# The sum of w_out's blocks by eight accumulating DMAs, in place of sixteen additions on GpSimd

## The chip, the cores and the metric

The kernel runs on one core of a Trainium2 chip. The metric is the device time of one execution in microseconds, taken as the median of three runs. Its engines are TensorE (PE; PEld is its weight load), VectorE (DVE), ScalarE (ACT), GpSimd (POOL) and SyncE (SP), which only issues DMAs here.

## What is computed

Everything is float32. A channel attention is followed by two feed-forward layers.

```python
# q, k, v: (1, 6016, 256)
qn = q / (norm(q, axis=1) + 1e-6);  kn = k / (norm(k, axis=1) + 1e-6)
a  = softmax(kn^T @ qn / tau, axis=-1)             # 256 x 256
x  = v @ a                                         # 6016 x 256
# layer 1: w_in (256, 2048), w_out (2048, 256), scalars s and b
h  = x @ w_in
x  = (s * max(h, 0)**2 + b) @ w_out
# layer 2: w_in, w_out of the same shapes, alpha (2048,)
h  = x @ w_in
out = (max(h, 0) + alpha * min(h, 0)) @ w_out
```

The scalar b of layer 1 adds b times the sum of w_out's rows to each output row. The kernel keeps it apart: it needs the column sums of layer 1's w_out, 256 numbers, before the first output tile of that layer is taken out of PSUM.

## The kernel before

**Runs and steps.** The tokens are cut into 6 pairs of tiles (512 tokens a tile, 448 in the last pair). Layer 1 is runs 0 to 5 and layer 2 is runs 6 to 11, one run for each pair. A run has 8 steps, and a step takes two of the 16 blocks of 128 hidden units. Inside a step the 2 x 2 block product (tokens by hidden units) is made by seven products in Strassen's manner (A11, S2, S3, S1, A12, A22, S4), and then the four result blocks C11, C12, C21, C22 are projected by w_out. Every float32 operand is split into a high part and a low part, and each product is three matmuls: L448 (high by high), L449 and L450.

**The split of labour.** TensorE makes the products (`product`, into the banks hab and hcd) and the projections (`project`, into acc). ACT copies out of PSUM (L683) and makes the high parts g_hi (L713); DVE adds to the block sums (L920), applies the gate (L931) and makes the low parts g_lo (L941). Each engine's program is an order written out by hand, and the engines wait for one another by semaphores. TensorE can't start the product S3 of a step before ACT's u2 copy, and can't start S1 and S4 before DVE's block sums.

**The prologue and the first run.** Up to about 57 us the kernel loads q and k, makes the attention matrix and multiplies it with w_in (`w1_block`, L557, copied by ACT in `w1_copy`, L616), so that v can be multiplied with the result. DVE makes the Strassen sums of the tokens (`x_sums`: L870, L872, L873, L875) and of the weights (`merge`: L850 to L852), and low parts of the weights (`w0_low`, L901) that the first products wait for. Step 2 of run 0 has one more merge on DVE, four instructions long. In steps 2 to 5, ACT and not DVE gates the block C22.

**w_out of layer 1.** SP loads it in eight pieces of 128 x 2 x 256 (256 KB), piece i holding rows of block i and of block i + 8, into two alternating buffers wo_raw (`load_wo`, L340). ACT makes the high part (L674), DVE the low part (`wo_low`, L908), one piece a step. GpSimd adds the two halves of each piece to wsum, 128 x 256 (`add_wsum`, L423): sixteen additions, each behind the one before. Piece i is loaded when DVE has split piece i - 2 and GpSimd has added it. At step 7 of run 0, TensorE waits for all sixteen additions and multiplies wsum by a column of ones (L510), which gives the column sums; DVE scales them to bias2. GpSimd has nothing else to do between its set-up and layer 2's weights.

Of the kernel before, what the change touches and what calls it, by code (L numbers as in the profile page):

```python
# [11 lines left out]
P = 128  # L12
# [71 lines left out]
def build(nc, q, k, v, tau, moe_w_in, moe_w_out, moe_s, moe_b, moe2_w_in, moe2_w_out, moe2_alpha, out):  # L84
# [14 lines left out]
    with ExitStack() as ctx:  # L99
# [7 lines left out]
        def at(name, offset, shape, dt):  # L107
            return nc.alloc_sbuf_tensor_at(name, [P] + shape, dt, offset=arena + offset)
# [20 lines left out]
        wo_raw = at("wo_raw", 194 * K, [2, 2, C], F32)  # L129
        ident = at("ident", 202 * K, [P], F32)  # L130
        ones = at("ones", 202 * K + 512, [P], F32)
        wsum = at("wsum", 203 * K, [C], F32)
        col = at("col", 204 * K, [64], F32)
        alph = at("alph", 204 * K + 256, [NF], F32)
        sign = at("sign", 204 * K + 320, [NF], F32)
# [166 lines left out]
        @block.sync  # L302
        def _(sp):
            def load_chunk(i):
                slot, r = i % RAW, ROWS_OF[i]
                wait(sp, squares_done, i - RAW + 1)
                wait(sp, qk_used, i - RAW + 1)
                for a, rows in enumerate((q_rows, k_rows)):
                    sp.dma_start(qk_raw[:, slot, a, 0:r, :], rows[:, ROW_AT[i]:ROW_AT[i] + r, :])\
                        .then_inc(qk_loaded[slot], 16)  # L310

            def load_v(pair, t):
                js = width(pair) // SQ
                src = v_squares(pair, t)
                dst, loaded = (v_first, v_first_loaded) if (pair, t) == (0, 1) else (v_raw, v_loaded)
                if pair > 0:
                    wait(sp, v_turned, 2 * CB * pair + CB * t)
                for g in range(G):
                    sp.dma_start(dst[g * SQ:(g + 1) * SQ, 0:js * CB, :], src[g]).then_inc(loaded, 16)

            def store_x2(run):
                w = width(run)
                for i, s in enumerate(X_ORDER):
                    sp.wait_ge(out_split, PROD * run + i + 1)
                    for part, x in enumerate((x_hi, x_lo)):
                        sp.dma_start(x2_dram[run, s, part, :, 0:w], f32(x[run % 2][:, s, 0:w])).then_inc(x2_stored, 16)

            def load_x(run):
                w = width(run)
                sp.wait_ge(x2_stored, 16 * 2 * PROD * min(run - 1, PAIRS))  # L330
                sp.wait_ge(m3_done, STEPS * (run - 1))
                for s in X_ORDER:
                    for part, x in enumerate((x_hi, x_lo)):
                        sp.dma_start(f32(x[run % 2][:, s, 0:w]), x2_dram[run - PAIRS, s, part, :, 0:w]).then_inc(x_loaded[run % 2], 16)

            def load_wo(i):
                wait(sp, wo_split, i - 1)
                if i >= 2:
                    sp.wait_ge(wsum_added, 2 * (i - 1))
                sp.dma_start(wo_raw[:, i % 2, :, :], wo_rows[0][i]).then_inc(wo_loaded[i % 2], 16)  # L340

            def store_y(run, t, gs=range(G)):
                sp.wait_ge(y_turned, 4 * (run - PAIRS) + y_order(run).index((t, CB - 2 if run < RUNS - 1 and t else CB - 1)) + 1)
                dst = out_squares(run - PAIRS, t)
                js = width(run) // SQ
                for g in gs:
                    sp.dma_start(dst[g], y_sq[g * SQ:(g + 1) * SQ, t, 0:js * CB, :]).then_inc(y_stored, 16)

            for i in range(CHUNKS):
                load_chunk(i)  # L350
            load_v(0, 0)
            load_v(0, 1)
            for b in range(CB):
                sp.dma_start(win[:, :, b, :], moe_w_in[b * P:(b + 1) * P, :].rearrange("p (q c) -> p q c", c=WQ))\
                    .then_inc(win_loaded, 16)
            load_wo(0)
            load_wo(1)
            for run in range(PAIRS):
                if run + 1 < PAIRS:
                    load_v(run + 1, 0)  # L360
                if run == 0:
                    for i in range(2, STEPS - 2):
                        load_wo(i)
                if run > 0:
                    store_x2(run - 1)
                if run + 1 < PAIRS:
                    load_v(run + 1, 1)
                if run == 0:
                    for i in range(STEPS - 2, STEPS):
                        load_wo(i)  # L370
            load_x(PAIRS)
            store_x2(PAIRS - 1)
            load_x(PAIRS + 1)
            for run in range(PAIRS + 1, RUNS):
                if run + 1 < RUNS:
                    load_x(run + 1)
                for t in range(2):
                    store_y(run - 1, t)
            store_y(RUNS - 1, 0)
            store_y(RUNS - 1, 1, range(0, G, 2))  # L380
            sp.wait_ge(y_stored, 16 * G * 2 * PAIRS)


        @block.gpsimd
        def _(pool):
            links = [0]

            def link(ins):
                links[0] += 1
                ins.then_inc(pool_chain, 1)  # L390
                pool.wait_ge(pool_chain, links[0])

            def load_w2(j):

                pool.wait_ge(m3_done, SWAP + j + 1)
                raw = ws_raw[:, j, :, :]
                pool.dma_start(raw[:, A11:S4 + 1:S4 - A11, :], w2_blocks[0, j]).then_inc(w2_loaded, 16)
                pool.dma_start(raw[:, A12:A22 + 1, :], w2_blocks[1, j]).then_inc(w2_loaded, 16)

            def load_wo2(j):  # L400

                for blk in range(4):
                    pool.wait_ge(used[blk], SWAP + j + 1)
                wait(pool, wo2_loaded, 16 * j)
                pool.dma_start(wo_pair(wo2_raw, j), wo_rows[1][j]).then_inc(wo2_loaded, 16)

            def merge(j):

                pool.wait_ge(w2_loaded, 32 * (j + 1))
                if j == 0:  # L410
                    pool.wait_ge(out_split, PROD * (PAIRS - 2) + 4)
                raw = [ws_raw[:, j, s, :] for s in range(PROD)]
                pool.tensor_tensor(raw[S3], raw[S4], raw[A11], ALU.subtract)
                link(pool.tensor_tensor(raw[S1], raw[S4], raw[A22], ALU.add))
                link(pool.tensor_tensor(raw[S2], raw[S1], raw[A11], ALU.subtract))
                pool.tensor_tensor(raw[S4], raw[A12], raw[S2], ALU.subtract).then_inc(s2_ready, 1)

            def add_wsum(i):
                pool.wait_ge(wo_loaded[i % 2], 16 * (i // 2 + 1))
                for h in range(2):  # L420
                    if i + h > 0:
                        pool.wait_ge(wsum_added, 2 * i + h)
                    pool.tensor_tensor(wsum[:], wsum[:], wo_raw[:, i % 2, h, :], ALU.add).then_inc(wsum_added, 1)  # L423

            pool.memset(ones[:], 1.0).then_inc(consts_ready, 1)
            for n, x in enumerate((tau, moe_s, moe_b)):
                pool.dma_start(scal_row[0:1, n:n + 1], x.rearrange("(a n) -> a n", a=1)).then_inc(small_loaded, 16)
            pool.dma_start(alpha_row[0:NF, :], moe2_alpha.rearrange("(f p) -> f p", p=P)).then_inc(small_loaded, 16)
            pool.memset(ident[:], 0.0).then_inc(consts_ready, 1)
            pool.memset(wsum[:], 0.0).then_inc(consts_ready, 1)  # L430
            pool.memset(tiny, 1e-30).then_inc(consts_ready, 1)
            pool.wait_ge(consts_ready, 4)
            pool.affine_select(out=ident[:], in_=ident[:], compare_op=ALU.not_equal, fill=1.0, base=0,
                               pattern=[[-1, P]], channel_multiplier=1).then_inc(consts_ready, 1)
            for i in range(STEPS):
                add_wsum(i)
            for j in range(STEPS):
                load_w2(j)
                if j > 0:
                    load_wo2(j - 1)  # L440
                merge(j)
            load_wo2(STEPS - 1)
# [3 lines left out]
        def _(pe):  # L446
# [44 lines left out]
            def step(run, j):  # L491
# [13 lines left out]
                    w1_block(4)  # L505
                if n == STEPS - 1:
                    pe.wait_ge(c21_read, STEPS - 1)
                    pe.wait_ge(wsum_added, 2 * STEPS)
                    for b in range(CB):
                        mm = pe.matmul(colsum_ps[:, b:b + 1], wsum[:, b * P:(b + 1) * P], ones[:, 0:1],  # L510
                                       start=True, stop=True)
                    mm.then_inc(colsum_ready, 1)
                pe.wait_ge(s1_done, n + 1)
                product(run, j, S2, a, False, False).then_inc(m6_done, 1)
# [637 lines left out]
```

## Time and profile before

| | us |
|---|---|
| median of 3 runs | 1041.67 (1041.46 to 1041.93) |
| the profiled execution | 1040.73 |
| its span, first to last instruction | 1038.9 |
| TensorE busy | 1027.5, 99% |
| VectorE busy | 852.6, 82% |
| ScalarE busy | 615.2, 59% |
| GpSimd busy | 57.3, 6% |

The profile is of one execution. The span leaves out 1.8 us around the first and the last instruction. Durations in the trace overlap where instructions are pipelined, for matmuls above all: one lasts 0.39 us by its row, and the next one starts 0.23 us after it. Such a delay is read from the starts of two neighbours. TensorE's granted clock is 0.998 of full speed over the span.

### The profile page before, as it was taken

How to read it: one execution, taken by the hardware profiler on the slowest of the kernel's cores; microseconds unless marked ns; L12 is line 12 of the kernel's file. 1: busy time of each engine (PE TensorE's matmuls, PEld its weight loads, DVE VectorE, ACT ScalarE, POOL GpSimd, SP SyncE). 2: the span in 40 equal slices, each digit the busy share in tenths (PEclk: the TensorE clock that was granted, in tenths of full speed). 3: DMA queues.
4: the chain of work that ended last, by engine and by line, in shares of the span. 5: the costliest groups of instructions: out<-in, count | busy, mean ns of one | idle time of the engine just before them, and what ended most of it. 6: DMA issues, size and time to landing. Idle time of an engine off the chain costs nothing.

```text
span 1038.9 us, 13267 instructions
## 1 busy us (share of the span) xinstructions
PE 1027.5 (99%) x4575; PEld 857.0 (82%) x4575; DVE 852.6 (82%) x1279; ACT 615.2 (59%) x1027; POOL 57.3 (6%) x85
## 2 busy tenths in 40 slices
PE   9999999999999999999999999999999999999996
PEld 7867788888888888888998888888888888888996
DVE  6889888888898888788998888777768777877875
ACT  5577766557566656566676665455545455455552
POOL 1011200000000000000651000000000000000000
PEclk9999999999999999999999999999999999999999
DMA  9910302302302310400641606004103203200202
GB/s 352 270 26 29 64 1 96 88 1 82 89 14 77 86 19 23 138 1 31 228 158 49 221 28 178 6 1 153 30 1 142 41 1 125 41 1 0 42 0 36
DMA packets 131139, 77.03 MB, mean 74 GB/s; under 512 B 101616, under 2 KB 107776, under 8 KB 131072
## 3 DMA queue, kind: packets, MB, share of 16 engines
q1 hardware_dynamic: 127712, 71.75, 23.2%
q0 software_dynamic: 1536, 4.20, 1.4%
q8 instruction: 36, 0.59, 0.2%
q10 hardware_dynamic: 1824, 0.23, 0.1%
q14 instruction: 31, 0.25, 0.1%
HBM read 48.44 MB, written 27.72 MB: 73 GB/s over the span
## 4 chain that ended last, share of the span: by engine, by line
PE 95%; DVE 3%; ACT 1%; issue 1%; DMA 0%; SPq 0%; DVEq 0%; ACTq 0%
PE acc L448 16%; PE acc L450 16%; PE acc L449 16%; PE hab L448 8%; PE hab L449 8%; PE hab L450 8%; PE hcd L448 6%; PE hcd L450 6%; PE hcd L449 6%; PE acc L537 3%; PE acc L557 0%; DVE g_lo L941 0%; DVE cb L920 0%; DMA qk_raw<-in_k_dram 0%; DVE cb L931 0%
## 5 line engine op out<-in xcount | busy, mean ns | idle before, releaser
L713 ACT ACTIVATE g_hi<-cb 128x512 fp32r<-128x512 f32 (+1 forms) x384 | 233.9, 620 | 199.4 <-DVE cb L935 123.5
L448 PE MATMUL acc<-g_hi,wo_hi 128*128 128x512 f32 (+1 forms) x768 | 296.1, 385 | 0.3 <-DVE g_lo L941 0.3
L449 PE MATMUL acc<-g_lo,wo_hi 128*128 128x512 f32 (+1 forms) x768 | 295.9, 385 | 0.0
L450 PE MATMUL acc<-g_hi,wo_lo 128*128 128x512 f32 (+1 forms) x768 | 295.9, 385 | 0.0
L941 DVE TENSOR_TENSOR g_lo<-cb,g_hi 128x512 fp32r<-128x512 f32 (+1 forms) x384 | 248.8, 689 | 41.4 <-ACT g_hi L713 39.2
L448 PEld LDWEIGHTS acc<-g_hi,wo_hi 128*128 128x128 f32 x768 | 144.2, 188 | 27.3 <-DVE g_lo L941 0.6
L450 PEld LDWEIGHTS acc<-g_hi,wo_lo 128*128 128x128 f32 x768 | 144.2, 188 | 27.0
L449 PEld LDWEIGHTS acc<-g_lo,wo_hi 128*128 128x128 f32 x768 | 144.2, 188 | 26.8
L935 DVE SCALAR_TENSOR_TENSOR cb<-cb,alph 128x512 f32<-128x512 f32 (+1 forms) x192 | 142.1, 740 | 20.8 <-ACT cb L683 14.7
L448 PE MATMUL hab<-x_hi,ws_hi 128*128 128x512 f32 (+1 forms) x384 | 150.6, 392 | 0.5 <-ACT u L683 0.4
L449 PE MATMUL hab<-x_lo,ws_hi 128*128 128x512 f32 (+1 forms) x384 | 148.1, 386 | 0.0
L450 PE MATMUL hab<-x_hi,ws_lo 128*128 128x512 f32 (+1 forms) x384 | 148.0, 385 | 0.0
L448 PE MATMUL hcd<-x_hi,ws_hi 128*128 128x512 f32 (+1 forms) x288 | 111.4, 387 | 1.2 <-DVE ws_lo L901 0.8
L923 DVE SCALAR_TENSOR_TENSOR cb<-hcd,sign,u 128x512 f32<-128x512 f32 (+1 forms) x96 | 70.4, 734 | 51.1 <-issue 51.1
L450 PE MATMUL hcd<-x_hi,ws_lo 128*128 128x512 f32 (+1 forms) x288 | 111.0, 385 | 0.0
L449 PE MATMUL hcd<-x_lo,ws_hi 128*128 128x512 f32 (+1 forms) x288 | 110.9, 385 | 0.0
L931 DVE SCALAR_TENSOR_TENSOR cb<-cb 128x512 f32<-128x512 f32 (+1 forms) x140 | 97.1, 693 | 4.8
L920 DVE TENSOR_TENSOR cb<-hcd,u 128x512 f32<-128x512 f32 (+1 forms) x96 | 65.0, 677 | 37.5 <-issue 22.5
L683 ACT ACTIVATE u<-hab,sign 128x512 f32<-128x512 f32 (+1 forms) x96 | 64.6, 673 | 50.9 <-PE hab L450 50.8
L683 ACT ACTIVATE u<-hab 128x512 f32<-128x512 f32 (+1 forms) x96 | 56.2, 585 | 56.5 <-PE hab L450 56.5
L448 PEld LDWEIGHTS hab<-x_hi,ws_hi 128*128 128x128 f32 x384 | 72.1, 188 | 18.0 <-ACT u L683 2.8
L449 PEld LDWEIGHTS hab<-x_lo,ws_hi 128*128 128x128 f32 x384 | 72.1, 188 | 13.7 <-issue 1.0
(117 smaller groups left out, 963.4 us busy)
## 6 DMA issues: line engine op xcount, KB each, us to landing
x_dram<-x_hi SPq DMA_DIRECT2D x35, 256.0 KB, 2.3
x_dram<-x_lo SPq DMA_DIRECT2D x35, 256.0 KB, 2.6
x_hi<-x_dram SPq DMA_DIRECT2D x35, 256.0 KB, 4.9
x_lo<-x_dram SPq DMA_DIRECT2D x35, 256.0 KB, 5.2
out_dram<-y_sq SPq DMA_DIRECT2D x40, 128.0 KB, 2.8
qk_raw<-in_q_dram SPq DMA_DIRECT2D x9, 512.0 KB, 11.2
qk_raw<-in_k_dram SPq DMA_DIRECT2D x9, 512.0 KB, 12.4
v_raw<-in_v_dram SPq DMA_DIRECT2D x36, 128.0 KB, 3.5
```

Of the source, the lines that this page charges most:

```text
L448: pe.matmul(dst, w_hi, m_hi, start=start, stop=False, skip_group_check=True)
L449: pe.matmul(dst, w_hi, m_lo, start=False, stop=False, skip_group_check=True)
L450: return pe.matmul(dst, w_lo, m_hi, start=False, stop=stop, skip_group_check=True)
L537: mm = pe.matmul(s_acc[:, m, 0:C], qk_raw[:, i % RAW, 1, r, m * P:(m + 1) * P], qk_raw[:, i % RAW, 0, r, :], start=(i == 0 and r == 0), st ...
L683: sc.activation(dst[:, 0:w], h_a[n % 2][:, 0:w], ACT.Copy, scale=scale).then_inc(done, 1)
L713: sc.activation(g_hi[:, blk, 0:w], cb[:, blk, 0:w], ACT.Copy).then_inc(g_hi_done[blk], 1)
L920: ve.tensor_tensor(out_, bank[:, 0:w], part[:, 0:w], ALU.add).then_inc(sum_done[blk], 1)
L923: ve.scalar_tensor_tensor(out=out_, in0=bank[:, 0:w], scalar=sign[:, f:f + 1], in1=part[:, 0:w], op0=ALU.mult, op1=ALU.add).then_inc(sum_d ...
L931: ve.scalar_tensor_tensor(out=c, in0=c, scalar=0.0, in1=c, op0=ALU.max, op1=ALU.mult)\
L935: ve.scalar_tensor_tensor(out=c, in0=c, scalar=alph[:, f:f + 1], in1=c, op0=ALU.mult, op1=ALU.max)\
L941: ve.tensor_tensor(g_lo[:, blk, 0:w], cb[:, blk, 0:w], f32(g_hi[:, blk, 0:w]), ALU.subtract)\
```

## The change

GpSimd no longer adds. It issues eight DMAs that read the pieces of w_out from DRAM a second time and add them to wsum in SBUF, each issued when the one before has landed, and the first one when SP's second piece has landed. The buffer wsum grows from 256 to 512 columns, as both halves of a piece keep their place in it, and lies at another address. TensorE adds the halves: for each block of 128 columns it makes two matmuls that accumulate in PSUM, four calls in place of two. SP's `load_wo` no longer waits for the additions.

```diff
-        wsum = at("wsum", 203 * K, [C], F32)
+        wsum = at("wsum", 205 * K, [2, C], F32)
...
             def load_wo(i):
                 wait(sp, wo_split, i - 1)
-                if i >= 2:
-                    sp.wait_ge(wsum_added, 2 * (i - 1))
                 sp.dma_start(wo_raw[:, i % 2, :, :], wo_rows[0][i]).then_inc(wo_loaded[i % 2], 16)
...
             def add_wsum(i):
-                pool.wait_ge(wo_loaded[i % 2], 16 * (i // 2 + 1))
-                for h in range(2):
-                    if i + h > 0:
-                        pool.wait_ge(wsum_added, 2 * i + h)
-                    pool.tensor_tensor(wsum[:], wsum[:], wo_raw[:, i % 2, h, :], ALU.add).then_inc(wsum_added, 1)
+
+                wait(pool, wsum_added, 16 * i)
+                pool.dma_start(wsum[:], wo_rows[0][i], accum_op=ALU.add).then_inc(wsum_added, 16)
...
+            pool.wait_ge(wo_loaded[1], 16)
             for i in range(STEPS):
                 add_wsum(i)
...
                 if n == STEPS - 1:
                     pe.wait_ge(c21_read, STEPS - 1)
-                    pe.wait_ge(wsum_added, 2 * STEPS)
+                    pe.wait_ge(wsum_added, 16 * STEPS)
                     for b in range(CB):
-                        mm = pe.matmul(colsum_ps[:, b:b + 1], wsum[:, b * P:(b + 1) * P], ones[:, 0:1],
-                                       start=True, stop=True)
+                        for h in range(2):
+                            mm = pe.matmul(colsum_ps[:, b:b + 1], wsum[:, h, b * P:(b + 1) * P], ones[:, 0:1],
+                                           start=h == 0, stop=h == 1)
                     mm.then_inc(colsum_ready, 1)
```

## Rows read from the trace of the kernel before

**Rows 1.** The page's busy times: engine, us, share of the span, instructions.

```profile
PE 1027.5 (99%) x4575; PEld 857.0 (82%) x4575; DVE 852.6 (82%) x1279; ACT 615.2 (59%) x1027; POOL 57.3 (6%) x85
```

**Rows 2.** Stretches: length, busy PE PEld DVE ACT POOL, clock, DMA share, GB/s.

```profile
80.00:90.00 10.00, 9.56 (x43) 7.62 (x42) 9.86 (x15) 4.76 (x9) 2.03 (x2) 1.00 0.10 28
...
150.00:200.00 50.00, 50.00 (x223) 41.40 (x222) 41.78 (x65) 32.59 (x57) 0.00 (x0) 1.00 0.27 85
```

**Rows 3.** Timeline of PE, 57 to 61 us: start, duration, instruction, [idle before <-releaser].

```profile
57.10 0.40 PE L450 MATMUL hab<-x_hi,ws_lo 128*128 128x512 f32 x1
58.29 0.47 PE L448 MATMUL hcd<-x_hi,ws_hi 128*128 128x512 f32 x1 [0.80 <-DVE ws_lo L901]
...
60.38 0.80 PE L448 MATMUL hab<-x_hi,ws_hi 128*128 128x512 f32 x1
```

**Rows 4.** Timeline of DVE, 57 to 60 us.

```profile
57.86 0.28 DVE L901 TENSOR_TENSOR ws_lo<-w_tmp,ws_hi 128x128 fp32r<-128x128 f32 x1
58.06 0.28 DVE L850 TENSOR_TENSOR w_tmp<-w_tmp 128x128 f32<-128x128 f32 x1
...
59.59 0.56 DVE L901 TENSOR_TENSOR ws_lo<-w_tmp,ws_hi 128x384 fp32r<-128x384 f32 x1 [0.59 <-ACT ws_hi L625]
```

**Rows 5.** Timeline of PE around 89 and 96 us.

```profile
88.92 0.39 PE L450 MATMUL hab<-x_hi,ws_lo 128*128 128x512 f32 x1
89.75 0.50 PE L448 MATMUL hcd<-x_hi,ws_hi 128*128 128x512 f32 x1 [0.44 <-DVE cb L920]
90.09 0.40 PE L449 MATMUL hcd<-x_lo,ws_hi 128*128 128x512 f32 x1
...
96.01 0.39 PE L450 MATMUL acc<-g_hi,wo_lo 128*128 128x512 f32 x1
96.84 0.50 PE L448 MATMUL hab<-x_hi,ws_hi 128*128 128x512 f32 x1 [0.44 <-ACT u L683]
```

**Rows 6.** Line L875, the last difference of x_sums: ns min/median/max, first and last start.

```profile
L875 DVE TENSOR_TENSOR xf<-xf x12: 617/683/1215, 53.7 to 561.5; 128x512 f32<-128x512 f32 x10, 128x448 f32<-128x448 f32 x2
```

**Rows 7.** Timeline of POOL: three of seven groups of additions, the next work.

```profile
50.21 4.13 POOL L423 TENSOR_TENSOR wsum<-wsum,wo_raw 128x256 f32<-128x256 f32 x4 [45.31 <-DMA wo_raw<-in_moe_w_out_dram]
...
83.18 2.11 POOL L423 TENSOR_TENSOR wsum<-wsum,wo_raw 128x256 f32<-128x256 f32 x2 [7.97 <-DMA wo_raw<-in_moe_w_out_dram]
93.03 1.88 POOL L423 TENSOR_TENSOR wsum<-wsum,wo_raw 128x256 f32<-128x256 f32 x2 [7.73 <-DMA wo_raw<-in_moe_w_out_dram]
...
480.58 0.76 POOL L397 DMA_DIRECT2D ws_raw<-in_moe_w_in_dram  x1 [353.09 <-PE hcd L450]
```

**Rows 8.** Timeline of DVE beside the pairs at 83 and 93 us.

```profile
83.47 2.98 DVE L941 TENSOR_TENSOR g_lo<-cb,g_hi 128x512 fp32r<-128x512 f32 x3
...
93.05 1.25 DVE L931 SCALAR_TENSOR_TENSOR cb<-cb 128x512 f32<-128x512 f32 x1
...
95.55 1.89 DVE L941 TENSOR_TENSOR g_lo<-cb,g_hi 128x512 fp32r<-128x512 f32 x3
```

**Rows 9.** Timeline of ACT, 55 to 58 us.

```profile
55.90 0.31 ACT L625 ACTIVATE ws_hi<-w_tmp 128x128 fp32r<-128x128 f32 x1
56.90 0.69 ACT L616 ACTIVATE w_tmp<-acc,col 128x512 f32<-128x512 f32 x1 [0.69 <-PE acc L557]
```

**Rows 10.** Tile wo_raw: GpSimd's issues in layer 2, landing of all its loads.

```profile
L405 POOL DMA_DIRECT2D wo_raw<-in_moe_w_out_dram x8: 722/723/724, 499.3 to 553.0; - x8
...
DMA to landing us min/median/max: 2.6/3.2/8.2
```

**Rows 11.** The chain that ended last, in order of time: the column sums.

```profile
136.14 0.34 PE hab L510 x4
```

**Rows 12.** Timeline of DVE beside GpSimd's first issues of layer 2.

```profile
481.02 0.62 DVE L931 SCALAR_TENSOR_TENSOR cb<-cb 128x448 f32<-128x448 f32 x1
...
482.55 0.62 DVE L931 SCALAR_TENSOR_TENSOR cb<-cb 128x448 f32<-128x448 f32 x1
```

**Rows 13.** Waits of SP's queue: in total, times, longest.

```profile
SPq L340 <- DVE wo_lo L908: 55.0, 5, 17.4
```

## The prediction

> **What bounds the kernel now.** I read the page first, then the table of stretches, then the timelines of TensorE (PE), VectorE (DVE) and ScalarE (ACT) over the first 140 us, where the changed lines run. TensorE is busy for 99% of the span [rows 1]. From 150 to 200 us it has no idle time, while from 80 to 90 us it has only 9.56 of 10 us [rows 2]. Where it flows, one matmul follows another every 0.22 to 0.23 us (50 us over 223 matmuls are 0.224) [rows 2]. So the end of the kernel is set by TensorE's order of matmuls, and a change counts only by a stall of TensorE that it adds or takes away. A stall taken away in the first 136 us should reach the end whole, since behind it TensorE has no gap in which to lose it again.
>
> The stalls are places where the start of the next matmul comes late by more than 0.23 us:
> - 57.10 to 58.29, 0.96 us too much. It waits for DVE's low half of weights (L901, 57.86 + 0.28) [rows 3, 4].
> - 88.92 to 89.75, 0.60 too much, and the next start, 90.09, another 0.11 late. It waits for DVE's L920 [rows 5].
> - 96.01 to 96.84, 0.60 too much and, if the restart costs the same, 0.11 more. It waits for ACT's L683 [rows 5], which stands in ACT's order behind a g_hi copy that waits for DVE's gate (L931).
>
> What the three have in common is GpSimd. While its additions run, DVE's instructions with two SBUF inputs are slow. The last of the four differences of x_sums, at 53.7, takes 1.215 us, where the median of its line is 0.683 [rows 6], beside GpSimd's four additions at 50.21 to 54.34 [rows 7]. Three g_lo at 83.47 take 2.98 us beside the pair at 83.18, and three without company take 1.89, so 1.09 us more [rows 7, 8]. The gate at 93.05 takes 1.25 instead of about 0.69, 0.56 more, beside the pair at 93.03 [rows 7, 8].
>
> **The change part by part.**
>
> *The sixteen additions go.* GpSimd's own time is worth nothing, as it is idle. What is worth something is DVE's.
>
> First stall. The four differences lose (1.22 - 0.68) x 4 = 2.1 us at most. DVE then would be ready for L901 well ahead, but its other input, ACT's second high half, ends at 55.90 + 0.31 = 56.21 [rows 9], so L901 could end near 56.6 and TensorE's 57.10 matmul is followed at 57.33: the 0.96 us is gone at that place. But the next product, hab at 60.38, waits for the third low half, which ends at 59.59 + 0.56 = 60.15 [rows 3, 4]. That one hangs on the merge at 58.06, which can't start before ACT's w1_copy(3) ends at 56.90 + 0.69 = 57.59 [rows 9], and this does not move, since ACT waits there for TensorE's own L557. So the merge starts 0.4 us earlier at best, 57.64, the low half ends at 59.74, and with the 0.15 us that TensorE took from the end of the first L901 (58.14) to its matmul (58.29) the product starts at 59.89 instead of 60.38. I take **0.49 us**. The bounds are 0, if some other link of this tight prologue holds, and 0.96 + 0.11 for a slow restart like the other's = 1.07.
>
> Second stall. DVE is busy for 9.86 of the 10 us from 80 to 90 [rows 2], so its lag is its own work. Of the seven groups of additions (three stand in [rows 7]) two pairs fall between 70 and 90 us, the one at 83.18 and one about 10 us ahead of it; I price both at 1.09 us. TensorE needs DVE's L920 0.60 us sooner, plus the 0.49 by which TensorE itself comes sooner: 1.09, against 2.18 on offer. Gone whole: **0.71 us**, with 0 below, if DVE is held by its inputs instead, and 0.71 above.
>
> Third stall. DVE's gate is 0.56 us shorter and everything ahead of it, from the second stall on, no longer lags. TensorE needs 0.60. I take **0.71 us**, between 0 and 0.71.
>
> The three later pairs meet a TensorE that hardly waits, and I give them nothing; another 0.3 us is the most that I can find there, in restarts like the 0.11.
>
> *The eight accumulating DMAs come.* The trace of before has no such DMA. The nearest rows are the eight plain loads of the same 256 KB issued by GpSimd: 0.72 us to issue each and 2.6 to 8.2 us, in the median 3.2, to land over both issuers [rows 10]. An accumulating one must read its destination as well. Lower bound of one turn (issue, landing, wait): 0.72 + 2.6 = 3.3 us. Upper bound: twice the slowest landing, 0.72 + 2 x 8.2 = 17.1. I take twice the median, 0.72 + 6.4 = 7.1 us, as the slow landing belonged to a queue full of q, k and win loads. They start when the second load of w_out has landed, near 50.2 us [rows 7], so they end at 50.2 + 8 x 7.1 = 107 us. TensorE asks for the sum at 136 [rows 11]. That cover is 85.8 us, 10.7 us for each of the eight; within it the DMAs cost **0**.
>
> They also read 2 MB from DRAM while the loads of w_out and v run. Those have steps of slack. Does issuing them slow DVE? Beside GpSimd's issue at 480.58 (0.76 us, the next one right behind it) DVE's L931 at 481.02 takes 0.62, and the next one, 482.55, without an issue beside it, takes 0.62 too [rows 7, 12]: nothing. The Trainium skill's page "SBUF — State Buffer", section "Who interferes with whom", says that a DVE instruction with two SBUF inputs contends with a GpSimd instruction that reads SBUF and not with one that only writes; the slowed instructions above agree with the first half. By its other rule, that VectorE in a two-port mode locks GpSimd out while it writes descriptors, an accumulating DMA's issue could be late by an instruction of DVE, about 0.7 us, well inside the cover.
>
> The rule that speaks against the change is in "Collectives: The Full Stack", section "The bandwidth ceiling: the fold count and why AG ≠ RS ≠ AR": an add in the DMA's path reads two sources and so runs at half the rate. No row here shows it. With the skill's factor the turn is the 7.1 us above and the sum is the same; without it, 3.9 us, and the sum is also the same.
>
> *load_wo loses its second wait.* SP waits for wo_split too, and that came last: the 55.0 us of idle time ahead of load_wo are put down to L908 in all five cases [rows 13]. Nothing moves, **0**. The buffer wsum is twice as wide, which lengthens one memset on GpSimd while the first loads are under way: **0**. The wait on wo_loaded[1] holds GpSimd, where the next work waits for TensorE until 480.58 us [rows 7].
>
> *Four more matmuls for the column sums.* Before, two calls show as four matmuls, and on the chain that ends last they are 0.34 us [rows 11]. Now there are four calls, so eight matmuls: **+0.34 us**, with the restart up to 0.45 and, if the added ones hide behind each other, no less than 0.2.
>
> Sum: 0.34 - 0.49 - 0.71 - 0.71 = -1.57 us. The profiled execution has a span of 1038.9 us and a time of 1040.73, 1.8 around it, and the median of the runs is 1041.67, 0.9 more. A shift of the span should shift the median alike: 1041.67 - 1.57 = **1040.1 us**, 0.15% less. A measurement here tells 0.2% from nothing, which is 2.1 us.
>
> **The rivals.**
>
> *All of it comes back.* The first stall whole (1.07), the other two (1.42) and 0.3 of restarts, less 0.34: -2.45, so 1039.2 us. For it: DVE is the releaser in the first two. Against: the ACT copy that doesn't move.
>
> *Nothing comes back.* The waits move to ACT or TensorE's own chain as DVE's go; only the matmuls stay: +0.34, 1042.0 us. For it: DVE and ACT are both close to TensorE there, ACT ends the third stall. Against: the stalls coincide with the slow DVE instructions, and later steps of the same shape have none (150 to 200 us) [rows 2].
>
> *The accumulating DMAs are late.* TensorE waits for wsum_added at step 7, in front of every later matmul. It decides from a turn of 10.7 us on, and costs 8 us for each microsecond above: a turn of 12 gives +10.4 and about 1050.5 us, the upper bound of 17.1 gives +51 and 1091. For it: they are in series, and nothing shows their price. Against: twice the median is 7.1.
>
> *The DMAs' issues take over the slowing of DVE*, so that the change does not free it: eight times 0.72 us, at other moments. It gives the time of the second rival. The row at 481.02 speaks against it [rows 12].
>
> **How the numbers follow.** The forecast (-1.0 to -2.0) 0.58, all of it back 0.20, nothing back (with the issues' slowing) 0.13, late DMAs 0.09. The range of 1039.0 to 1042.3 takes in the first three cases and leaves out the late DMAs and a little on either end, nearly 2 in 10. Faster by over 0.2% means below 1039.6: the full recovery and a bit of the forecast, 0.24. Slower means above 1043.8: the late DMAs, 0.08. The same: 0.68.
>
> **What would show it.** The stretch from 150 us on starts about 1.5 us earlier; L870 to L875 and g_lo fall back to 0.69; the starts of TensorE have no hole at 89 and 96 us; the first hole shrinks and its rest moves in front of the product at 60; the eight matmuls of the column sums take 0.7 us on the chain; POOL's eight DMAs are 4 to 8 us apart and end before 115 us. I am wrong if TensorE's first idle before the column sums is longer than 0.3 us, or if the holes stay where they are with DVE's instructions short.

## The result, and the profile after

The changed kernel takes 1038.77 us in the median of 9 runs (1038.03 to 1040.18), and the kernel before, run beside it, 1041.52 (1041.23 to 1042.42). The ratio is 0.9974, with a 95% interval of 0.9966 to 0.9982: 2.7 us faster, with 1.9 to 3.5 in the interval. The forecast was 1040.1, 1.6 us under 1041.67, with a range that ended at 1039.0. The profiled execution is the slowest of the nine, 1040.18 us with a span of 1038.4.

GpSimd's timeline after shows what took the place of [rows 7]:

```profile
50.68 1.26 POOL L419 DMA_DIRECT2D wsum<-in_moe_w_out_dram  x1 [45.40 <-DMA wo_raw<-in_moe_w_out_dram]
56.08 1.20 POOL L419 DMA_DIRECT2D wsum<-in_moe_w_out_dram  x1 [4.14 <-DMA wsum<-in_moe_w_out_dram]
...
86.44 1.20 POOL L419 DMA_DIRECT2D wsum<-in_moe_w_out_dram  x1 [4.31 <-DMA wsum<-in_moe_w_out_dram]
```

The view of the tile wsum gives how long they took from issue to landing:

```profile
DMA to landing us min/median/max: 4.3/4.5/5.8
```

An accumulating DMA of 256 KB costs 1.20 us to issue, where a plain one costs 0.72, and lands after 4.5 us in the median, where the plain loads of wo_raw, GpSimd's and SP's together, took 3.2 [rows 10]. From the first issue to the eighth are 35.8 us, 5.1 us a turn. The last has landed near 92 us, 42 us before TensorE asks.

VectorE has lost its slow instructions. From the view of line L873, which was L875 in [rows 6], and from its timeline, beside [rows 8]:

```profile
L873 DVE TENSOR_TENSOR xf<-xf x12: 617/684/685, 53.8 to 560.0; 128x512 f32<-128x512 f32 x10, 128x448 f32<-128x448 f32 x2
```

```profile
83.23 1.89 DVE L939 TENSOR_TENSOR g_lo<-cb,g_hi 128x512 fp32r<-128x512 f32 x3
```

The longest difference went from 1215 to 685 ns, and three g_lo from 2.98 to 1.89 us. In the stretch that answers to [rows 2], TensorE is now always busy while VectorE has time left, 8.84 us of 10 in place of 9.86:

```profile
80.00:90.00 10.00, 10.00 (x46) 8.29 (x45) 8.84 (x15) 6.34 (x12) 2.41 (x2) 1.00 0.46 77
90.00:100.00 10.00, 10.00 (x46) 8.29 (x45) 8.68 (x12) 8.30 (x14) 0.00 (x0) 1.00 0.12 31
```

TensorE's timeline around the first products answers to [rows 3]:

```profile
57.63 0.80 PE L445 MATMUL hab<-x_hi,ws_hi 128*128 128x512 f32 x1
...
58.50 0.39 PE L447 MATMUL hab<-x_hi,ws_lo 128*128 128x512 f32 x1
58.73 0.40 PE L445 MATMUL hcd<-x_hi,ws_hi 128*128 128x512 f32 x1
...
59.42 1.88 PE L555 MATMUL acc<-win,a_t 128*128 128x512 f32 x4
61.25 0.47 PE L445 MATMUL hab<-x_hi,ws_hi 128*128 128x512 f32 x1
61.56 0.39 PE L446 MATMUL hab<-x_lo,ws_hi 128*128 128x512 f32 x1
```

58.50 is followed at 58.73, and no longer 1.19 us later. Part of that hole has moved to the product behind the L555 group: from the group's start to the product's it is now 1.83 us (59.42 to 61.25), and before it was 1.31 (59.07 to 60.38).

The first product itself is at 57.63 us and was at 56.23. Ahead of it lie one longer memset, the first group of additions that is gone, and the first two of the new DMAs. But it moves from execution to execution of one kernel (56.23 and 57.39 before, 57.63 and 56.33 after), and over all profiles but e5's, whose execution took 1143.23 us at a granted clock of 0.85 and is left out, it lies between 56.2 and 58.3 us, in no order of the kernels. So starts are compared from there. The table has the start of the first matmul of some steps of run 0 (step 8 is the first of run 1) less that of the first product, from TensorE's timelines:

| kernel | first product | step 1 | step 3 | step 4 | step 7 | step 8 |
|---|---|---|---|---|---|---|
| before | 56.23 | 13.18 | 34.33 | 45.50 | 77.00 | 87.74 |
| before, second profile | 57.39 | 12.99 | 34.16 | 44.75 | 76.84 | 87.56 |
| after | 57.63 | 12.31 | 32.76 | 42.96 | 73.71 | 84.86 |
| after, second profile | 56.33 | 12.32 | 32.75 | 42.95 | 73.72 | 84.87 |

Against the first profile of before, 0.87 us are won by step 1, 1.57 by step 3, 2.54 by step 4 and 3.29 by step 7. Between steps 7 and 8 stand the column sums, and there 0.41 is lost, so that 2.88 us remain. In its last 60 us this profile of after lost 0.9 us again, at the same order of matmuls. The second profile lost 0.6 there and e3's (below) under 0.1, while before's own second profile lost 0.6 against its first, so I take it for scatter between executions.

The chain that ended last has the column sums as one piece, 0.34 us before [rows 11]:

```profile
134.22 0.79 PE hab L508 x8
```

### The profile page after: what moved, and what is told of

Read it like the earlier page. It is cut to its first block, busy times and chain, and to the rows that moved or that the text cites. A ratio compares the mean times of both kernels' runs of the same rounds, so it can differ in the third digit from the quotient of the medians.

```text
span 1038.4 us, 13254 instructions
## 1 busy us (share of the span) xinstructions
PE 1028.9 (99%) x4579; PEld 859.1 (83%) x4579; DVE 847.0 (82%) x1279; ACT 615.2 (59%) x1027; POOL 52.9 (5%) x77
## 4 chain that ended last, share of the span: by engine, by line
PE 97%; DVE 1%; ACT 0%; DMA 0%; issue 0%; SPq 0%; DVEq 0%; ACTq 0%
PE acc L445 16%; PE acc L447 16%; PE acc L446 16%; PE hab L445 8%; PE hab L446 8%; PE hab L447 8%; PE hcd L447 6%; PE hcd L445 6%; PE hcd L446 6%; PE acc L535 4%; PE acc L555 1%; DMA qk_raw<-in_k_dram 0%; PE hcd L555 0%; PE hab L555 0%; ACT L792 0%
## 5 line engine op out<-in xcount | busy, mean ns | idle before, releaser
L939 DVE TENSOR_TENSOR g_lo<-cb,g_hi 128x512 fp32r<-128x512 f32 (+1 forms) x384 | 245.7, 682 | 41.3 <-ACT g_hi L711 39.2
## 6 DMA issues: line engine op xcount, KB each, us to landing
qk_raw<-in_q_dram SPq DMA_DIRECT2D x9, 512.0 KB, 10.6
```

Of the source, the lines that this page charges most:

```text
L939: ve.tensor_tensor(g_lo[:, blk, 0:w], cb[:, blk, 0:w], f32(g_hi[:, blk, 0:w]), ALU.subtract)\
```

## The experiments

The theory (A): GpSimd's additions slow VectorE, TensorE waits for it, and the accumulating DMAs cost nothing. The rival (B): the gain comes from elsewhere, as the other place of the buffer, a load queue with one wait less, or the DMAs themselves. All times are medians, each beside the kernel before in the same set.

| run | us | before | ratio, 95% interval |
|---|---|---|---|
| e1, changed kernel | 1039.01 | 1041.31 | 0.9977, 0.9968 to 0.9987 |
| e2, no additions | 1038.11 | 1041.31 | 0.9969, 0.9959 to 0.9979 |
| e3, two calls | 1038.05 | 1041.31 | 0.9968, 0.9956 to 0.9981 |
| e4, additions kept behind the DMAs | 1044.99 | 1041.31 | 1.0036, 1.0024 to 1.0049 |
| e5, additions kept at their place | 1041.96 | 1041.32 | 1.0008, 0.9999 to 1.0017 |
| e6, first two pieces' additions alone | 1038.85 | 1041.32 | 0.9976, 0.9967 to 0.9986 |
| e7, last six pieces' additions alone | 1040.89 | 1041.32 | 0.9996, 0.9987 to 1.0005 |
| e8, sixteen half DMAs | 1038.18 | 1041.32 | 0.9970, 0.9958 to 0.9981 |
| e9, one addition at the end | 1038.34 | 1041.35 | 0.9968, 0.9956 to 0.9981 |
| e10, 24 DMAs | 1076.25 | 1041.35 | 1.0331, 1.0317 to 1.0345 |

And from TensorE's timelines, as in the table above:

| run | first product | step 1 | step 3 | step 4 | step 7 | step 8 |
|---|---|---|---|---|---|---|
| e2, no additions | 56.91 | 12.31 | 32.74 | 42.94 | 73.71 | 84.42 |
| e3, two calls | 57.12 | 12.32 | 32.77 | 42.97 | 73.73 | 84.44 |
| e4, kept behind the DMAs | 56.31 | 16.19 | 37.36 | 47.99 | 80.17 | 91.36 |
| e11, kept at their place | 56.42 | 12.96 | 34.13 | 44.74 | 76.89 | 88.07 |
| e6, first two | 57.01 | 12.30 | 32.76 | 42.96 | 73.72 | 84.43 |
| e7, last six | 56.56 | 12.30 | 33.47 | 44.08 | 76.35 | 87.06 |
| e8, half DMAs | 56.20 | 12.30 | 32.73 | 42.93 | 73.70 | 84.41 |
| e9, one addition | 58.26 | 12.32 | 32.77 | 42.97 | 73.74 | 84.45 |

**e1, the changed kernel again**, without an edit.

> The changed kernel once more, as the reference of this set. Both theories: 2.7 us under the kernel before, 2.3 to 3.2 with the spread of its runs. In its profile the start of the first product (about 56 to 58 us) may lie anywhere within 1.5 us, since that stretch has none of the changed instructions in it; counted from there, the product of step 9 should come 2.9 us sooner than before, as in the first profile.

It is 2.3 us under before, and the gain up to step 8 is the first profile's within 0.01 us (84.87 and 84.86), although the first product comes 1.3 us earlier. Step 9 stands 2.87 us sooner than before, as expected.

**e2, no additions.**

```diff
+ADDED = ()
...
-                if i >= 2:
-                    sp.wait_ge(wsum_added, 2 * (i - 1))
+                wait(sp, wsum_added, 2 * sum(a <= i - 2 for a in ADDED))
...
-            for i in range(STEPS):
+            for i in ADDED:
                 add_wsum(i)
...
-                    pe.wait_ge(wsum_added, 2 * STEPS)
+                    pe.wait_ge(consts_ready, 4)
```

> The kernel before with the sixteen additions left out and nothing in their place; the column sums are made from a buffer of zeros by the two calls of before (left out: the b term). Theory A, GpSimd's additions slow VectorE and so TensorE, and the DMAs are free: 3.2 us under the kernel before, that is the changed kernel's 2.7 and the 0.45 of its four more matmuls. Theory B, the gain has another source (another place of the buffer, one wait less on the load queue, the DMAs in place of engine work): less than 1.5 us under before.

3.2 us under before, and up to step 7 its starts are those of the changed kernel within 0.02 us. So the whole gain is there without any DMA and with the buffer at its old place. This kernel also lacks the load queue's wait for the additions. No run takes that wait away alone, but the trace of before shows that it never came last: GpSimd had added each later piece at least 15 us before VectorE had split it (piece 2 at 75.21 and 90.30 us), and the load waits for both.

**e3, two calls for the column sums.**

```diff
-                        for h in range(2):
-                            mm = pe.matmul(colsum_ps[:, b:b + 1], wsum[:, h, b * P:(b + 1) * P], ones[:, 0:1],
-                                           start=h == 0, stop=h == 1)
+                        for h in range(1):
+                            mm = pe.matmul(colsum_ps[:, b:b + 1], wsum[:, h, b * P:(b + 1) * P], ones[:, 0:1],
+                                           start=True, stop=True)
```

> The changed kernel with two calls for the column sums in place of four; it sums only the first half of each piece (left out: the second half). Theory A: 0.45 us under the changed kernel, 3.2 under before, and equal to the kernel without additions within 0.3. If the DMAs cost something, this one stays above the kernel without additions by that much.

1038.05 and 1038.11 without any DMA: the eight DMAs cost nothing that shows, in the times or in the starts (84.44 and 84.42 at step 8). Less the changed kernel's 84.86 the four matmuls are 0.42 to 0.44 us; in the medians it is 0.96, of which the rest is not explained and is of the size of the spread.

**e4, the additions kept, each pair behind a DMA.** The additions go into a buffer of their own, side.

```diff
                 pool.dma_start(wsum[:], wo_rows[0][i], accum_op=ALU.add).then_inc(wsum_added, 16)
+                pool.wait_ge(wo_loaded[i % 2], 16 * (i // 2 + 1))
+                for h in range(2):
+                    if i + h > 0:
+                        pool.wait_ge(side_added, 2 * i + h)
+                    pool.tensor_tensor(side[:], side[:], wo_raw[:, i % 2, h, :], ALU.add).then_inc(side_added, 1)
...
                 wait(sp, wo_split, i - 1)
+                if i >= 2:
+                    sp.wait_ge(side_added, 2 * (i - 1))
```

> The changed kernel with its DMAs, and beside them GpSimd's sixteen additions as before, into a buffer that nobody reads, with the wait of the load queue on them. Theory A: all of the gain is lost and the four matmuls stay: 0.3 to 0.6 us above before. Theory B: it stays 2 us or more under before.

The sign is A's, the size is neither's: 3.7 us slower than before. The kernel lost 3.0 of it ahead of step 1 (16.19 and 13.18). The second pair, which ran at 52 to 54 us before, now has to wait for a DMA and falls on the low halves that TensorE waits for. GpSimd's and VectorE's timelines of e4:

```profile
56.28 2.36 POOL L428 TENSOR_TENSOR side<-side,wo_raw 128x256 f32<-128x256 f32 x2
```

```profile
55.10 2.96 DVE L897 TENSOR_TENSOR x_lo<-xf,x_hi 128x512 fp32r<-128x512 f32 x3
57.98 0.81 DVE L854 TENSOR_TENSOR w_tmp<-w_tmp 128x128 f32<-128x128 f32 x1
58.71 0.68 DVE L897 TENSOR_TENSOR x_lo<-xf,x_hi 128x512 fp32r<-128x512 f32 x1
59.31 0.28 DVE L909 TENSOR_TENSOR ws_lo<-w_tmp,ws_hi 128x128 fp32r<-128x128 f32 x1
```

TensorE's timeline and, below it, the stretch (length, PE, PEld, DVE, ACT and POOL busy, granted clock, DMA share, GB/s):

```profile
57.17 0.40 PE L457 MATMUL hab<-x_hi,ws_lo 128*128 128x512 f32 x1
59.74 0.53 PE L455 MATMUL hcd<-x_hi,ws_hi 128*128 128x512 f32 x1 [2.17 <-DVE ws_lo L909]
60.07 0.63 PE L456 MATMUL hcd<-x_lo,ws_hi 128*128 128x512 f32 x1
60.50 0.63 PE L457 MATMUL hcd<-x_hi,ws_lo 128*128 128x512 f32 x1
60.92 3.12 PE L565 MATMUL acc<-win,a_t 128*128 128x512 f32 x4
63.48 0.80 PE L455 MATMUL hab<-x_hi,ws_hi 128*128 128x512 f32 x1
```

```profile
60.00:64.00 4.00, 4.00 (x8) 1.96 (x8) 3.10 (x7) 1.35 (x3) 1.19 (x1) 0.57 0.48 66
```

The hole is 2.57 us and was 1.19, 1.38 more. Behind an idle time of 2.17 us the granted clock is 0.57 over the 4 us from 60 to 64: 0.50, the lower of TensorE's two levels (1.2 and 2.4 GHz), up to 63, and 0.79 in the last microsecond. Matmuls then follow one another after 0.43 us and not 0.23, and the L565 group takes 2.56 us where it took 1.31 before: 2 x 0.20 + 1.25 = 1.65. Both together are 3.03, the whole loss.

**e5 and e11, the additions kept at their place.** Two pairs run first, then DMAs and pairs take turns.

```diff
-            pool.wait_ge(wo_loaded[1], 16)
+            add_side(0)
+            add_side(1)
             for i in range(STEPS):
                 add_wsum(i)
+                if i >= 2:
+                    add_side(i)
```

> As the fourth, with the idle additions now ahead of the DMAs, so that they fall where they fell before: four from 50.2 us on, then a pair after each load of w_out. The fourth lost 3.7 us, since its second pair met the low halves that TensorE waits for and a TensorE idle for 2.2 us came back at a lower clock. Theory A: here the first product's successors stand where they stood in the kernel before, within 0.3 us up to step 6, and the four matmuls add 0.45: 0.3 to 0.6 us above before. Theory B (the DMAs or the new place help by themselves): 1 us or more under before.

> The fifth kernel once more for its profile, as the first one was disturbed. Counted from the first product, TensorE's starts stand within 0.3 us of those of the kernel before up to step 6, and 0.45 later from step 8 on.

0.6 us above before (0.1 under to 1.8 above in the interval), as A expects, and not a microsecond under it. The DMAs, the new place and size of the buffer and the four matmuls, with the additions beside them, win nothing. e11 is the same kernel once more, for its profile, at 1042.26 us. Up to step 7 its starts are before's second profile's (e12, below) within 0.06 us (76.89 and 76.84), and at step 8 they are 0.51 later. From before's first profile they are 0.76 away at step 4, where I had expected 0.3 at most.

**e6, the additions of the first two pieces alone.** The form is e2's, with this line, and TensorE waits for these additions:

```diff
-ADDED = ()
+ADDED = (0, 1)
```

> The kernel before with the additions of the first two pieces alone, those at 50 to 54 us (left out: the additions of the other six). If each group of additions costs what TensorE's starts gave back at its place: the first stall stays (0.87 us of the 3.32), the rest goes: 2.45 us under before. By the prediction's sizes it would keep 0.49 and win 1.42 to 1.7.

The time is as expected, 2.5 us under before, but the reason given is wrong: in the profile the first stall has gone as well (step 1 at 12.30), and up to step 8 nothing of the gain is missing (84.43, and 84.42 without additions). The 0.7 us by which its median lies above e2's is inside their intervals. GpSimd's and VectorE's timelines of e6:

```profile
49.71 3.90 POOL L424 TENSOR_TENSOR wsum<-wsum,wo_raw 128x256 f32<-128x256 f32 x4 [44.74 <-DMA wo_raw<-in_moe_w_out_dram]
```

```profile
51.21 0.68 DVE L871 TENSOR_TENSOR xf<-xf 128x512 f32<-128x512 f32 x1
51.92 1.10 DVE L873 TENSOR_TENSOR xf<-xf 128x512 f32<-128x512 f32 x1
52.95 1.21 DVE L874 TENSOR_TENSOR xf<-xf 128x512 f32<-128x512 f32 x1
54.08 0.68 DVE L876 TENSOR_TENSOR xf<-xf 128x512 f32<-128x512 f32 x1
```

GpSimd starts when w_out's first piece lands, which doesn't depend on TensorE's and VectorE's prologue. In this execution VectorE came to the differences 0.8 us later than in before's profile and GpSimd half a microsecond earlier, so two of the four are slow and not four. VectorE then is just in time for TensorE.

**e7, the additions of the last six pieces alone**, ADDED = (2, 3, 4, 5, 6, 7).

> The kernel before with the additions of the last six pieces alone, those from 73 us on (left out: the additions of the first two). Counted from the first product the start of step 1 comes 0.87 us sooner; if the costs add up, the end comes 0.87 sooner as well, since TensorE then waits for the same late VectorE at 89 us a little longer, the rest is lost again: 0.4 to 0.9 us under before. By the prediction's 0.49 for the first stall, 0.5.

0.4 us under before (1.4 under to 0.5 above in the interval), at the lower edge of the expected band and not clear of nothing. Steps 1 to 8 take 74.76 us (87.06 - 12.30) where the kernel without additions takes 72.11: the six later pairs cost 2.65 us. One hole in its timeline of TensorE is new, behind the last pair:

```profile
127.23 0.39 PE L451 MATMUL acc<-g_hi,wo_lo 128*128 128x512 f32 x1
128.02 0.50 PE L449 MATMUL hab<-x_hi,ws_hi 128*128 128x512 f32 x1 [0.40 <-ACT u L684]
```

```profile
124.21 1.88 POOL L424 TENSOR_TENSOR wsum<-wsum,wo_raw 128x256 f32<-128x256 f32 x2 [5.67 <-DMA wo_raw<-in_moe_w_out_dram]
```

```profile
124.28 1.21 DVE L932 SCALAR_TENSOR_TENSOR cb<-cb 128x512 f32<-128x512 f32 x1
```

That pair met VectorE's gate, which took 1.21 us in place of 0.69, and ACT's high half and then its u copy stand behind the gate. So the late pairs, which the prediction gave nothing, can open a stall of 0.56 us as well.

**e12, the kernel before again**, without an edit.

> The kernel before once more, for a second profile. The sixth and seventh both lost the first stall, so its size must depend on how VectorE's four differences and the landing of w_out's first pieces fall against each other in one execution. If so, the step from the first product to step 1 is here between the 10.2 us of the changed kernel and about 13.2 less 0 to 0.9 of before's own, in other words shorter than in the first profile where the first product comes later than 56.23 us, and the same where it comes as early. The holes at 89 and 96 us do not depend on it: from step 2 to step 9 the starts stand as in the first profile within 0.2 us.

Its first hole is 1.02 us, 0.79 too much, and was 1.19, with the first product 1.2 us later. The differences' lines took 0.68, 1.10, 1.21 and 1.21. So the first stall is there again, a little smaller. Its time is 1042.49 us, beside 1042.39 for a run of the same kernel. (The 10.2 us in the expectation is a slip; the changed kernel's step 1 stands at 12.31.) The part of the expectation on later steps missed: between steps 3 and 4 this execution took 10.59 us where the first took 11.17, so the hole at 96 us varies too. Its pair begins 36.80 us after the first product in both. VectorE's timeline of e12 shows what differs:

```profile
94.03 0.69 DVE L931 SCALAR_TENSOR_TENSOR cb<-cb 128x512 f32<-128x512 f32 x1
...
95.97 2.43 DVE L941 TENSOR_TENSOR g_lo<-cb,g_hi 128x512 fp32r<-128x512 f32 x3
```

In the first profile the pair slowed the gate (1.25 us [rows 8]) and left the g_lo alone; here the gate had started 0.16 us ahead of the pair and kept its 0.69, and a g_lo was slowed instead. What a pair costs TensorE hangs on which instruction of VectorE it meets.

And from step 4 to step 7 this profile took 32.09 us, where the first took 31.50. e11 took 32.15 there and e7 32.27, and all three took 10.6 between steps 3 and 4. So of four profiles with these additions the first is the odd one, with the dearest third stall and the cheapest later pairs.

**e8, sixteen half DMAs.**

```diff
-                wait(pool, wsum_added, 16 * i)
-                pool.dma_start(wsum[:], wo_rows[0][i], accum_op=ALU.add).then_inc(wsum_added, 16)
+                for h in range(2):
+                    wait(pool, wsum_added, 16 * (2 * i + h))
+                    pool.dma_start(wsum[:], wo_rows[0][i][:, h, :], accum_op=ALU.add).then_inc(wsum_added, 16)
...
-                    pe.wait_ge(wsum_added, 16 * STEPS)
+                    pe.wait_ge(wsum_added, 32 * STEPS)
                     for b in range(CB):
-                        for h in range(2):
-                            mm = pe.matmul(colsum_ps[:, b:b + 1], wsum[:, h, b * P:(b + 1) * P], ones[:, 0:1],
-                                           start=h == 0, stop=h == 1)
+                        mm = pe.matmul(colsum_ps[:, b:b + 1], wsum[:, b * P:(b + 1) * P], ones[:, 0:1],
+                                       start=True, stop=True)
```

> The changed kernel with sixteen accumulating DMAs of half a piece (128 KB) into one buffer of 256 columns, so that two calls are enough for the column sums. A turn of the eight was 4.7 to 6 us; if a half takes 4 to 4.6, the last lands at 115 to 125 us, before TensorE asks at 134, and the time is the changed kernel's less 0.45: 3.2 us under before. If a half takes as long as a whole, 5.1, they end at 132 and the gain is the same with no reserve; from 5.3 on it is lost in a wait.

The view of wsum for e8:

```profile
L420 POOL DMA_DIRECT2D wsum<-in_moe_w_out_dram x16: 853/862/926, 50.5 to 102.6; - x16
...
DMA to landing us min/median/max: 3.0/3.1/3.7
```

A half takes 0.86 us to issue and lands after 3.1, a turn is 52.1 / 15 = 3.5 us, and the last has landed near 106 us, sooner than the 115 to 125 that I expected. With no additions and two calls this is the best version in medians of those that compute the whole result, 1038.18 us, 3.1 under before; 0.6 and 0.8 us under the two medians of the changed kernel, which is the 0.43 of the four matmuls and scatter.

**e9, one addition at the end.**

```diff
+            pool.wait_ge(wsum_added, 16 * STEPS)
+            pool.tensor_tensor(wsum[:, 0, :], wsum[:, 0, :], wsum[:, 1, :], ALU.add).then_inc(wsum_folded, 1)
```

> The changed kernel, but GpSimd adds the two halves of the sum once, when the last accumulating DMA has landed (about 92 us), and the column sums are two calls again. The two matmuls less give 0.45 us. The one addition beside VectorE costs at most the 0.5 us that half a pair costs it, and TensorE feels between 0 and 0.5 of it, since this is where it had its stalls at 89 and 96 us: between 3.2 and 2.7 us under before, so no better than the sixteen half DMAs.

1038.34 us, 3.0 under before, not to be told from e8. Its addition ran at 91.52 for 0.82 us, and TensorE's starts do not show it (84.45 at step 8).

**e10, 24 DMAs in series.**

```diff
-                wait(pool, wsum_added, 16 * i)
-                pool.dma_start(wsum[:], wo_rows[0][i], accum_op=ALU.add).then_inc(wsum_added, 16)
+                for r in range(3):
+                    wait(pool, wsum_added, 16 * (3 * i + r))
+                    pool.dma_start(wsum[:], wo_rows[0][i], accum_op=ALU.add).then_inc(wsum_added, 16)
...
-                    pe.wait_ge(wsum_added, 16 * STEPS)
+                    pe.wait_ge(wsum_added, 48 * STEPS)
```

> The changed kernel with each piece added three times, so 24 accumulating DMAs in series (left out: the right sum, it is three times as large). Theory A: one turn is 5.1 us (eight took 41 us from 50.7 us on), so the last lands near 173 us, TensorE waits for it from 134 us on, 39 us, and some more for its lower clock after the wait: 37 to 41 us above before. If turns get shorter or overlap, less than 30. It gives the price of the rival with late DMAs, which was forecast to begin at 10.7 us a turn.

34.9 us above before, less than the 37 to 41 expected, as the series ended 5 us sooner than by turns of 5.1. TensorE's timeline of e10:

```profile
133.34 0.39 PE L448 MATMUL acc<-g_hi,wo_lo 128*128 128x512 f32 x1
167.56 1.84 PE L509 MATMUL hab<-ones,wsum 128*128 128x1 f32 x8 [33.83 <-DMA wsum<-in_moe_w_out_dram]
169.25 0.77 PE L446 MATMUL hab<-x_hi,ws_hi 128*128 128x512 f32 x1
...
170.68 0.63 PE L446 MATMUL hcd<-x_hi,ws_hi 128*128 128x512 f32 x1
```

The series began at 52.61 us and ended at 167.5, 4.8 us a turn. With it the rival of the late DMAs has its price: TensorE waits in full for what is late and comes back at half its clock (0.55 granted from 170 to 175 us), with 0.43 us from one matmul to the next. Eight DMAs would have to take 10.4 us each to reach TensorE's 134; they take half of that.

## Why the prediction missed

The mechanism was right: GpSimd's additions slow VectorE, TensorE waits for VectorE, and the DMAs hide. The failure is in the sizes of what comes back, and in one term that was put at nothing. The real time lies 0.2 us below the range in the first set, and at its lower end, 1039.01, in the second.

- **VectorE's slowing and the stalls behind it.** Shown by e2, e5 and e6 with e7: additions out, the gain is there with or without DMAs; additions back at their place, it has gone. The Trainium skill, "SBUF — State Buffer", section "Who interferes with whom", has a VectorE instruction with two SBUF inputs contend with a GpSimd instruction that reads SBUF. The trace agrees: no instruction of VectorE was edited, and the 1215 ns became 685, while the block sums (L920), which read one input from PSUM, took 0.68 to 0.69 us beside the additions too. No run puts a GpSimd instruction that only writes beside them.
- **First stall, forecast 0.49.** Measured 0.87 in the profiles of the first set, 0.68 against before's second profile. The link named for what remains held: VectorE's merge starts right behind w1_copy(3), and the product behind the L555 group starts 3.62 us after the first product, and 4.15 before, 0.53 less. One reading was wrong: before, that product (60.38) did not wait for the low half, which ended at 60.15, but came straight behind its group. It waits after the change, and the 0.33 us that I left out is there. The first matmul behind an L557 group starts the next one 0.63 us later when TensorE comes without a pause, and 0.31 later when it has waited, so a wait there is partly free. e6 adds that the stall hangs on how two independent streams fall; in the medians the first two pieces' additions cost 0.4 (e7) to 0.7 us (e6 less e2), and neither is clear of the spread.
- **Second stall, forecast 0.71.** Measured 0.70 (steps 1 to 3: 21.15 and 20.45), and 0.73 against before's second profile.
- **Third stall, forecast 0.71.** Measured 0.97 (steps 3 to 4: 11.17 and 10.20), because a smaller hole of the same step, which waited for ACT's copy for S2, closed too. Against the second profile, whose pair missed the gate, it is 0.39.
- **The three later pairs, forecast 0: the step of the prediction that failed.** From step 4 to step 7 TensorE took 31.50 us before and 30.75 after: 0.75 us, most of it in seven delays of 0.04 to 0.12. I saw them, put their most at 0.3, and gave it only to the rival. Against before's second profile it is 1.33 us, and e11 and e7 lie 1.40 and 1.52 above the 30.75. After the change not one start between 69 and 134 us comes late by over 0.03 us. What I had wrong is that these pairs meet a TensorE that hardly waits. It waits often and briefly, and behind a wait of under 0.1 us the next matmul came late by about 0.11 again, as behind the 0.60 at 96.84. At 107, 118 and 128 us the wait was for ACT's copy, behind a high half that waits for VectorE's gate; the one at 132.43 was for VectorE's L920 itself.
- **Column sums, forecast +0.34.** 0.41 to 0.45 in the profiles; the restart that follows was the upper value I had named.
- **The DMAs, forecast 0 with turns of 7.1 us.** 0 shown by e3 against e2, and turns of 5.1. The issue is dearer than a plain one's (1.20 and 0.72 us) and slows nothing: VectorE's instructions of 128 x 512 with two SBUF inputs took 0.67 to 0.69 us beside an issue, all 66 of them in after, e8, e9 and e10. A page of the Trainium skill, "Collectives: The Full Stack", section "The bandwidth ceiling: the fold count and why AG ≠ RS ≠ AR", has an add run at half the rate for its two reads, measured there on a collective; here the landing of 256 KB grew from 3.2 to 4.5 us, by 40%. How the rate alone changed is not shown: half the bytes (e8) still took 3.1 us, so much of a landing does not go with its size.
- **load_wo's wait and the memset, forecast 0.** The tile's loads wait for L906 as before, and the trace of before has the additions done 15 us or more ahead of that wait's end (e2).

Sum by the first profile: -0.87 - 0.70 - 0.97 - 0.75 + 0.41 = -2.88 us, against -2.75 in the medians of the first set and -2.30 in the second. By before's second profile: -0.68 - 0.73 - 0.39 - 1.33 + 0.43 = -2.70. The forecast of -1.57 was short by 1.31 or 1.13 us, of which the later pairs are 0.75 or 1.33 (by the second the third stall gave 0.32 less than forecast). The case that came true is nearest to the rival "all of it comes back", with -2.45, to which I gave 0.20. My argument against it, the ACT copy that doesn't move, held, and was outweighed by the small delays. That its sum comes close is partly luck: it has the first stall at 1.07, which was 0.68 to 0.87, and the rest at 0.3. Open is why executions of one kernel differ by 1 to 2 us; the first product moves by 2 us without a cause that I found.

## What to carry to other kernels

An idle engine's work is not free if it slows a busy one: look for the busy engine's longest instances beside their median, and see what ran at the same time. Where the bounding engine waits often and briefly, add up every start that comes late, from its timeline, and not only the holes that the view of waits names; here they were a quarter of what the stalls gave back by one profile of before, and four tenths by the other. And compare executions from a fixed point of the order behind the part that wanders: the kernels without the late additions agree there within 0.07 us up to step 7. One profile is not enough where two streams meet: two of before differ by 0.75 us at step 4, since the same pair of additions met another instruction.

## What the runs showed of the hardware

- An accumulating DMA of 256 KB from DRAM into SBUF: 1.20 us to issue, 4.3 to 5.8 to land, 4.8 to 5.1 a turn in series; of 128 KB: 0.86, 3.0 to 3.7 and 3.5.
- A VectorE instruction of 128 x 512 with two SBUF inputs beside the issue of an accumulating DMA took 0.67 to 0.69 us, as without one (66 of them in after, e8, e9 and e10, each at least 0.1 us beside the issue).
- An idle time of 2.17 us of TensorE (e4) was followed by a granted clock of 0.50 from 60 to 63 us, and cost 1.65 us beside the 1.38 by which the hole had grown. Behind the idle times of 0.80 and 0.44 us of the kernel before the granted clock stayed at 1.00, and the next matmul was late by 0.08 to 0.11 us and no more.
- Where GpSimd adds two operands of 128 x 256, VectorE's instruction of 128 x 512 with two SBUF inputs took up to 1.25 us in place of 0.68, and in the extreme case, e4's second difference, 1.76 (below). Those that read one input from PSUM, the bank hcd in L920, kept their 0.68 to 0.69 beside the additions, all 14 of them in before, e12, e4, e7 and e11.

```profile
51.23 1.76 DVE L880 TENSOR_TENSOR xf<-xf 128x512 f32<-128x512 f32 x1
```
